# The inner layer of the last chunk: pairs of blocks by seven block products instead of eight

## What was changed

In the last chunk the blocks H are taken in pairs: 2 blocks x 2 halves of the tokens, a 2 x 2 block matrix product over 2 halves of the 512 inputs. The first pair stays plain (48 matmuls of 384 columns). The other seven pairs use seven products of 6 matmuls with sums of weight blocks (GpSimd) and of x blocks (VectorE); three products are copied out of PSUM (`keep3`), the others accumulate on them, and VectorE adds the rest (`sum3`, `add3`). The summed weights are split on the chip for each pair: high parts by ScalarE, low parts by VectorE for pairs 1 and 2 and by GpSimd from pair 3 (the fourth) on. The weights for these pairs are loaded raw from `w1_in` into three sets; only the B units and the first pair use the ring, with four buffers. The last chunk runs in the order `LAST`. The split weights of the second layer and its y share memory with the x blocks, so that part of them is made after the last product; `w_out` of the second layer is loaded after it too, and is scaled by `g_ln` while it is split, now before pair 0 on ScalarE. Pair 0 of the second layer stands before the last three units of 384 columns.

```diff
+NPAIR3 = NF1 // 2
+LAST = [("P", 0), ("P", 1), ("P", 2), ("B", 0), ("P", 3), ("P", 4), ("B", 1), ("P", 5), ("P", 6), ("B", 2), ("P", 7), ("B", 3)]
+PRODUCTS3 = [(S2, T2, 2), (A11, B11, 0), (S1, T1, 1), (S3, T3, 2), (A12, B21, 0), (S4, B22, 1), (A22, T4, 2)]
+L6, L1, L5, L7, L2, L3, L4 = range(7)
+SETS3 = ((0, 1, 2), (3, 4, 5))
+WSET = (None, 0, 1, 2, 0, 1, 0, 1)
+FIRST3 = (3, 0, 1, 2)
+Y3 = [(g, m, half) for g in range(3) for m in range(KC) for half in (1, 0)] + [
+    (3, 0, 1), (3, 1, 1), (3, 2, 1), (3, 0, 0), (3, 1, 0), (3, 2, 0), (3, 3, 1), (3, 3, 0)]
+Y3_AT = {u: n for n, u in enumerate(Y3)}
+Y3_BANKS = (6, 7, 3, 4) * 6 + (6, 7, 0, 1, 2, 4, 6, 7)
+OPEN3 = 5
+BEFORE_PAIR0 = 5
+TILE3 = {(0, 0): 0, (1, 1): 1, (0, 1): 2, (1, 0): 3}
+TILES3 = [(0, 0), (1, 1), (0, 1), (1, 0)]
+RING3 = 4
...
+W2_ORDER = [T2, B11, T1, T3, B21, B22, T4]
+W2_FIRST = 4
...
+            def load_set(p, after):
+                if after is not None:
+                    sp.wait_ge(l_done, l_at(after, L4))
+                s = WSET[p]
+                raw = w3_raw[s][:, 0:4].rearrange("p a k n -> p (a k n)")
+                sp.dma_start(raw, w1_in[:, 2 * p:2 * p + 2].rearrange("p j k n -> p (j k n)")).then_inc(w3_in[s], 16)
...
-            load_w(NM * NC + NW - 1)
-            sp.wait_ge(x_done, len(PARTS) * NP)
-            sp.wait_ge(xc_split, KC * NC + 2 * KC)
+            sp.wait_ge(yb_done, B3)
+            load_set(3, None)
+            load_last(4)
+            load_last(5)
+            load_set(4, 1)
+            load_set(5, 2)
+            for n in range(6, 10):
+                load_last(n)
+            sp.wait_ge(l_done, l_at(3, L4))
             for b, k, f in ((B11, 0, 0), (T1, 0, 1), (B21, 1, 0), (B22, 1, 1)):
-                sp.dma_start(w2_in_raw[:, b], w2_in[:, HK * k:HK * (k + 1), 512 * f:512 * (f + 1)]).then_inc(w2i_in, 16)
+                sp.dma_start(w2_in_raw[b][:], w2_in[:, HK * k:HK * (k + 1), 512 * f:512 * (f + 1)]).then_inc(w2i_in, 16)
             sp.dma_start(gln[:], g_ln).then_inc(gln_in, 16)
-            sp.wait_ge(yb_done, B3)
-            sp.dma_start(w2_out_raw[:], w2_out).then_inc(w2o_in, 16)
...
+            def sum_w3(p):
+                s = WSET[p]
+                a11, a12, a21, a22, s1, s2, s3, s4 = [w3_raw[s][:, n] for n in range(8)]
+                pool.wait_ge(w3_in[s], set_loads(p))
+                pool.tensor_tensor(s1, a21, a22, ALU.add).then_inc(w3_sum, 1)
+                pool.tensor_tensor(s3, a11, a21, ALU.subtract).then_inc(w3_sum, 1)
+                pool.wait_ge(w3_sum, 4 * p - 3)
+                pool.tensor_tensor(s2, s1, a11, ALU.subtract).then_inc(w3_sum, 1)
+                pool.wait_ge(w3_sum, 4 * p - 1)
+                pool.tensor_tensor(s4, a12, s2, ALU.subtract).then_inc(w3_sum, 1)
+            def w3_low(p):
+                s = WSET[p]
+                pool.wait_ge(w3_sum, 4 * p)
+                pool.wait_ge(w3_hi_done, 2 * p - 1)
+                pool.tensor_tensor(w3_lo[s][:, 0:2], w3_raw[s][:, 0:2], w3_hi[s][:, A11:A12 + 1].bitcast(F32), ALU.subtract)\
+                    .then_inc(w3_split, 1)
+                pool.wait_ge(w3_hi_done, 2 * p)
+                pool.tensor_tensor(w3_lo[s][:, 3:8], w3_raw[s][:, 3:8], w3_hi[s][:, A22:S4 + 1].bitcast(F32), ALU.subtract)\
+                    .then_inc(w3_split, 1)
+            sum_w3(1)
+            sum_w3(2)
+            late = None
+            for kind, n in LAST:
+                if late is not None:
+                    g_low(h3_index(late, 2))
+                    g_low(h3_index(late, 3))
+                    late = None
+                if kind == "P":
+                    if n == 5:
+                        sum_w2i()
+                    elif n == 6:
+                        sum_w2i_last()
+                        pool.memset(st[:], -0.5).then_inc(powc_done, 1)
+                    g_low(h3_index(n, 0))
+                    g_low(h3_index(n, 1))
+                    late = n
+                elif n == 0:
+                    sum_w3(3)
+                    w3_low(3)
+                    sum_w3(4)
+                    w3_low(4)
+                elif n == 1:
+                    sum_w3(5)
+                    w3_low(5)
+                    sum_w3(6)
+                    w3_low(6)
+                elif n == 2:
+                    sum_w3(7)
+                    w3_low(7)
+                else:
                     sum_y(0)
-                    y_low(0)
+                    y_low(0, 0)
+                    y_low(0, 1)
...
+            def keep3(p, product):
+                act.wait_ge(l_done, l_at(p, product))
+                if p > 1:
+                    act.wait_ge(l_added, 3 * (p - 1) - (product == L6))
+                act.activation(kept3[:, product], bank[SETS3[p % 2][PRODUCTS3[product][2]]][:, 0:CHL], ACT.Copy).then_inc(l_kept, 1)
...
+            for b in XS_ORDER:
+                xs_high(b)
+            w3_high(1)
...
+            late = None
+            for kind, n in LAST:
+                if late is not None:
+                    g_high(h3_index(late, 2))
+                if kind == "P" and n:
+                    keep3(n, L6)
+                    keep3(n, L1)
+                if late is not None:
+                    g_high(h3_index(late, 3))
+                    late = None
+                if kind == "P":
+                    if n:
+                        keep3(n, L5)
+                    if n == NPAIR3 - 1:
+                        w2i_high(W2_ORDER[W2_FIRST])
+                    tanh(h3_index(n, 0))
+                    if n == 0:
+                        w3_high(2)
+                    tanh(h3_index(n, 1))
+                    g_high(h3_index(n, 0))
+                    tanh(h3_index(n, 2))
+                    g_high(h3_index(n, 1))
+                    tanh(h3_index(n, 3))
+                    late = n
+                elif n == 0:
+                    for i in range(2 * KC):
+                        first_y3(i)
+                        if i == 1:
+                            w3_high(3)
+                        if i == 4:
+                            w3_high(4)
+                elif n == 1:
+                    w3_high(5)
+                    w3_high(6)
+                elif n == 2:
+                    w3_high(7)
+                    for b in W2_ORDER[:W2_FIRST]:
+                        w2i_high(b)
+                else:
+                    y_high(0, 0)
+                    y_high(0, 1)
+                    for b in W2_ORDER[W2_FIRST + 1:]:
+                        w2i_high(b)
+                    y_high(0, 2)
+                    for j in range(NF2):
+                        w2o_high(j)
...
+            def sum3(p, other):
+                dve.wait_ge(l_kept, 3 * (p - 1) + (3 if other == L5 else 2))
+                dve.tensor_tensor(kept3[:, other], kept3[:, other], kept3[:, L1], ALU.add).then_inc(l_sum, 1)
+            def add3(p, q):
+                a, b, c = [bank[x][:, 0:CHL] for x in SETS3[p % 2]]
+                if q == 1:
+                    dve.wait_ge(l_done, l_at(p, L7))
+                    dve.wait_ge(l_sum, 2 * p - 1)
+                    dve.tensor_tensor(kept3[:, 4], c, kept3[:, L5], ALU.add).then_inc(l_added, 1)
+                elif q == 2:
+                    dve.wait_ge(l_done, l_at(p, L3))
+                    dve.wait_ge(l_sum, 2 * p)
+                    dve.tensor_tensor(b, b, kept3[:, L6], ALU.add).then_inc(l_added, 1)
+                else:
+                    dve.wait_ge(l_done, l_at(p, L4))
+                    dve.tensor_tensor(c, c, kept3[:, L1], ALU.add).then_inc(l_added, 1)
...
+                if s == CHUNK_STARTS[NC] - 4:
+                    for b in XS_ORDER[:4]:
+                        xs_low(b)
+                if s == CHUNK_STARTS[NC] - 3:
+                    xs_add()
+                if s == CHUNK_STARTS[NC] - 2:
+                    for b in XS_ORDER[4:]:
+                        xs_low(b)
+                if s == CHUNK_STARTS[NC] - 1:
+                    w3_low(1)
...
+            late = None
+            for kind, n in LAST:
+                if late is not None:
+                    silu(h3_index(late, 3))
+                    late = None
+                if kind == "P":
+                    if n:
+                        sum3(n, L5)
+                        add3(n, 1)
+                        sum3(n, L6)
+                        silu(h3_index(n, 0))
+                        add3(n, 2)
+                        silu(h3_index(n, 1))
+                        add3(n, 3)
+                    else:
+                        silu(h3_index(n, 0))
+                        w3_low(2)
+                        silu(h3_index(n, 1))
+                    silu(h3_index(n, 2))
+                    late = n
+                elif n == 0:
+                    continue
+                elif n == 1:
+                    for i in range(2 * KC):
+                        add_y3(2 * KC + i)
+                elif n == 2:
+                    for i in range(2 * KC):
```

(151 more changed lines are left out.)

351 lines of the change are left out of this document (195 added, 156 removed).

## What the kernel has to compute

```python
# per head: softmax(q k^T / 8, causal) v and a memory read, gated -> x (2304 x 512)
h = x @ w_in                      # _moe_ref:  512 x 2048
g = h * (1.0 / (1.0 + np.exp(-h)))
x = g @ w_out                     #            2048 x 512
h = x @ w_in                      # _moe2_ref: 512 x 1024
...                               # softmax over h, h * softmax, layer norm, g_ln
return ln @ w_out                 #            1024 x 512
```

## The kernel as it stood

| | |
|---|---|
| median of 3 runs | 828.6 us (827.9 to 829.65) |
| the profiled execution, its own time | 829.01 us |
| its span in the trace | 827.2 us |
| PE busy | 799.7 us, 97% |
| DVE, ACT, POOL busy | 536.9, 436.6, 439.8 us |
| granted TensorE clock over the span | 0.988 of full |
| last chunk, first matmul | 489.5 us |

### One profiled run, no edit

How to read it: one execution, slowest core, us unless ns; L and a number is a source line. 1 busy time by engine, 2 the same in 40 slices (tenths; PEclk the granted TensorE clock), 3 DMA queues, 4 the chain that set the end, 5 groups by cost and what they waited for, 6 DMA issues and landing times.

```text
span 827.2 us, 12894 instructions
## 1 busy us (share of the span) xinstructions
PE 799.7 (97%) x4466; PEld 682.2 (82%) x4466; DVE 536.9 (65%) x1016; ACT 436.6 (53%) x953; POOL 439.8 (53%) x455
## 2 busy tenths in 40 slices
PE   5888899999999999999999999999999999999998
PEld 3666788888888888878888889999999888888886
DVE  6889685786965857777675342144439677766673
ACT  5889676665655646656555234325135444444431
POOL 6898477767754546456454314173535545545510
PEclk8889999999999999999999999999999999999999
DMA  6622348668575455364543458333300000000001
GB/s 162 176 80 63 107 163 284 201 213 270 174 255 186 136 186 171 108 205 146 170 144 128 153 156 314 130 123 132 119 22 0 26 26 27 22 17 26 26 13 51
DMA packets 68431, 105.71 MB, mean 128 GB/s; under 512 B 29072, under 2 KB 40336, under 8 KB 68240
## 3 DMA queue, kind: packets, MB, share of 16 engines
q1 hardware_dynamic: 68064, 104.85, 38.7%
q10 hardware_dynamic: 304, 0.05, 0.0%
HBM read 83.38 MB, written 21.50 MB: 127 GB/s over the span
## 4 chain that ended last, share of the span: by engine, by line
PE 87%; DVE 7%; POOL 2%; ACT 1%; issue 1%; SPq 1%; DMA 1%; POOLq 0%; DVEq 0%; ACTq 0%
PE banks L1577 23%; PE banks L1589 22%; PE banks L1732 11%; PE banks L1659 10%; PE banks L1553 6%; PE banks L1526 5%; PE banks L1477 4%; PE banks L1719 2%; DVE pt_lo L1212 2%; PE banks L1483 1%; PE banks L1543 1%; DVE neg_max L1194 1%; POOL prob L740 1%; DMA q_raw<-in_q_t 1%; DVE phi L1161 1%
## 5 line engine op out<-in xcount | busy, mean ns | idle before, releaser
L1589 PE MATMUL banks<-g_hi,wr 128*128 128x512 f32 (+1 forms) x640 | 196.0, 375 | 0.4 <-POOL g_lo L758 0.4
L1589 PEld LDWEIGHTS banks<-g_hi,wr 128*128 128x128 f32 x640 | 118.5, 188 | 15.2 <-POOL g_lo L758 0.8
L1577 PE MATMUL banks<-xc_hi,wr 128*128 128x512 f32 x384 | 130.6, 401 | 0.0
L740 POOL TENSOR_SCALAR prob<-prob,inv_sum,gate_all 128x576 f32<-128x576 f32 (+2 forms) x144 | 106.4, 749 | 40.5 <-DVE inv_sum L1205 40.4
L758 POOL TENSOR_TENSOR g_lo<-gu,g_hi 128x512 fp32r<-128x512 f32 x48 | 63.6, 1326 | 117.5 <-ACT g_hi L936 117.4
L1589 PE MATMUL banks<-g_lo,wr 128*128 128x512 f32 (+1 forms) x320 | 117.6, 367 | 0.0
L894 ACT ACTIVATE pt_hi<-banks 128x512 fp32r<-128x512 f32 x144 | 71.6, 519 | 50.5 <-PE banks L1526 49.0
L1212 DVE TENSOR_TENSOR pt_lo<-banks,pt_hi 128x512 fp32r<-128x512 f32 x144 | 81.7, 585 | 8.0 <-ACT pt_hi L894 7.0
L887 ACT ACTIVATE prob<-banks,neg_max 128x576 f32<-128x576 f32 (+2 forms) x144 | 78.1, 549 | 14.0 <-DVE neg_max L1194 10.3
L1577 PEld LDWEIGHTS banks<-xc_hi,wr 128*128 128x128 f32 x384 | 72.2, 188 | 14.2
L1526 PE MATMUL banks<-ident,prob 128*128 128x128 f32 x400 | 65.4, 287 | 10.7 <-DVE pt_lo L1212 7.2
(11 more groups left out here) (146 smaller groups left out, 1878.5 us busy)
## 6 DMA issues: line engine op xcount, KB each, us to landing
wr<-split_w SPq DMA_DIRECT2D x96, 512.0 KB, 3.5
split_w<-wr SPq DMA_DIRECT2D x32, 512.0 KB, 4.6
k_raw<-in_k_t SPq DMA_DIRECT2D x16, 288.0 KB, 3.1
out<-o SPq DMA_DIRECT2D x18, 256.0 KB, 2.0
q_raw<-in_q_t SPq DMA_DIRECT2D x16, 256.0 KB, 2.8
vm_raw<-in_v_main SPq DMA_DIRECT2D x16, 256.0 KB, 3.4
wr_raw<-in_w_in SPq DMA_DIRECT2D x16, 256.0 KB, 4.0
wr_raw<-in_w_out SPq DMA_DIRECT2D x16, 256.0 KB, 4.0
```

The lines of the kernel that those rows point to most:

```text
L740: pool.tensor_scalar(pr, pr, inv_sum[i % 2][:, columns(t, h)], gate, ALU.mult, ALU.mult).then_inc(prob_done, 1)
L1577: mm = pe.matmul(out_bank, w[:, a, k], x[:, k], start=(i == 0), stop=(i == 3 * KC - 1))
L1589: mm = pe.matmul(out_bank, w[:, a, k], g, start=(i == 0), stop=(i == 11))
```

## A guess before measuring

TensorE was taken as the limit in the last chunk, never waiting, with other engines' work hidden. 7.2 us saved less 3.5 us of stalls gave 3.7 us: 828.6 - 3.7 = 824.9 us, range 821.8 to 829.0.

## Timing with the edit

Slower: a run takes 0.94% more time than it did.

The changed kernel takes 836.51 us (median of five runs, 833.74 to 838.84), against 828.6 us before. The ratio over the executions of both kernels is 1.0094, 95% interval 1.0064 to 1.0124; a further execution of the kernel before took 1048.98 us and is not counted. The changed kernel is slower by 7.9 us. The profiled execution took 837.17 us, with a span of 835.4 us.

A forecast was written before the change was run, and what follows sets the result against it.

The forecast's parts named there:

- The gain: Last chunk's hidden layer: 42 fewer matmuls of 384 columns at 0.170 us take 7.2 us off the path setting the end.
- The start of the chunk: Last chunk's start: VectorE done at 496.5 us, block products begin at 497.7; it just fits, with 1.5 us of stall.
- ScalarE's keeping copies: Last chunk's start: ScalarE's copies of products queue behind VectorE's new work, given 1.5 us of stall.
- The middle: Later in the last chunk: GpSimd's g_lo and two weight sets per back group leave it full but not over, 0.5 us.
- the forecast's strongest way to slower: Every pair: product, keeping copy, sum, product stalls by over 1 us; with the seams TensorE loses 10 us: 831.4 us.
- The seam to the second layer: Between last chunk and second layer: later splits and fewer units behind pair 0 cost 1.5 us.
- The three reasons given: Second layer's start: y and w2 splits follow the last product, reusing its memory; three units, not six, behind pair 0: 1.5 us.
- three stall terms: Stalls of 1.5 us at the last chunk's start, 0.5 us later from GpSimd, 1.5 us before the second layer: 3.5 us.

## Looking back

### Why the prediction was wrong

The forecast was 824.9 us (821.8 to 829.0), faster with a chance of 0.72. Measured were 836.5 us against 828.6.

The main cause: the change takes 7.3 us of matmuls away but makes TensorE lose 14.6 us more. Of these, 4.8 us are lost at the start of the last chunk and 4.1 in pair 7 of the hidden blocks. There VectorE's additions, which free TensorE's banks, come late behind the new sums and low parts in VectorE's queue, and VectorE and GpSimd slow each other. Another 4.4 us are lost at the seam to the second layer, whose preparation now comes after the last product; the last 1.3 us are in pair 6.

- **The gain, 42 matmuls x 0.170 = 7.2 us: right.** (By the starts in the trace a matmul is 0.1733 us; the count of 117 or 118 in 20 us holds also those that reach over an edge of the window.) The kernel before with just 42 of these matmuls left out took 821.29 us against 828.54, 7.25 us less, with TensorE busy throughout the chunk.
- **The start of the chunk, forecast 1.5 us of stall, measured 4.8: the step that failed first.** The prediction added up VectorE's sums and low parts at 1.0 us for 768 columns and compared the end of the sum with the start of pair 1. Both halves failed. The price is 0.95 us alone, but 1.4 to 1.5 us for seven of the twelve, six of them beside GpSimd's sums of weight blocks; with these sums cut to a sixteenth of their columns all but one fell to 0.95 to 0.97 us, the seam got 2.5 us shorter and the kernel took 832.7 us. And the additions of the chunk before, which free TensorE's banks, stand between these operations in VectorE's queue: TensorE stopped for 1.54 and 2.68 us before pair 0, not at pair 1. The prediction had counted these additions as 2.8 us of load and not asked when each must be done. With them ahead of most of the new work (834.1 us) these waits were gone, but pairs 0 to 2 lost 2.6 us, so both the order and the amount count. The stall that the prediction did allow for, ScalarE's keeping copies, did not come here; it showed only in that reordered kernel, as 1.1 us.
- **The middle, forecast 0.5 us, measured 1.3.** GpSimd's sums for the second layer's weights (1024 columns, 2.4 to 2.7 us) ran beside pairs 5 and 6. In pair 5 VectorE's sum of two kept products took 2.10 us instead of 0.56; the SiLUs behind it and ScalarE's splits and tanh behind these came late, and TensorE waited 0.99 us in pair 6 for ScalarE's copy. That this one sum is the whole cause is read from the order of the trace and was not tested alone. The chain of seven products itself, the forecast's strongest way to slower, did not stall in pairs 1 to 5: the kernel did get slower, but not that way.
- **Pair 7: no stall was forecast, 4.1 us were measured.** The prediction did not follow VectorE's queue there. In it, low parts of the second layer's weights stand ahead of the additions; they waited for ScalarE, which had waited for GpSimd's last weight sum (done at 592.4 us). TensorE waited 1.67 and 0.26 us for the additions and lost 1.6 us more at half clock. With the low parts behind the additions the pair took 7.28 us, no loss.
- **The seam to the second layer, forecast 1.5 us, measured 4.4.** The three reasons given were right (splits that can only follow the last product since they reuse its memory, w2's among them, and three units behind pair 0 instead of six), their size was not: 1.7 us ahead of pair 0 and 2.6 us around pair 1, where VectorE still worked off low parts of the output weights, layer norm and additions, so that TensorE waited 2.05 us. With those low parts placed ahead of pair 0's sums, in a gap of 2.7 us, the loss around pair 1 fell to 0.5 us, but the loss ahead of pair 0 grew to 2.3 us, as low parts moved there met GpSimd's sums of y, and pair 0 lost 2.5 us itself, as a copy and an addition that it waits for stood behind the high and low parts of the output weights.
- **The range.** Each stall was taken at its likely size with no room upward; three stall terms that can only grow were summed to 3.5 us, with an upper end of 7.6 us (829.0), and came to 14.6.

With VectorE's order changed at both places, the start of the chunk and from the third back group on, the kernel took 830.07 us against 828.24. So these two orders are worth about 6 us (6.4 by the medians, 5.5 by the ratios to the kernel before), and they alone do not make the change pay. Moving the low parts of the weights from GpSimd to VectorE gave nothing back: with those of pairs 3 to 7 on VectorE it took 837.4 us against 836.5. What the changed kernel would take with VectorE and GpSimd kept apart throughout was not tried; the cut of GpSimd's sums at the start of the chunk is the only place where their effect on each other was tested.

The chain from VectorE in pair 7, as the trace of the changed kernel has it (GpSimd's sum, ScalarE's high parts, VectorE's low part, then the addition):

```profile
591.63 0.73 POOL L998 TENSOR_TENSOR w_raw<-w_raw 128x256 f32<-128x256 f32 x1
```

```profile
592.40 1.28 ACT L1166 ACTIVATE w_hi<-w_raw 128x1280 fp32r<-128x1280 f32 x1 [3.50 <-POOL w_raw L998]
593.58 3.88 ACT L1248 ACTIVATE w_first<-w_in_raw 128x1024 fp32r<-128x1024 f32 x4
```

```profile
594.65 3.15 DVE L1632 TENSOR_TENSOR w_in_lo<-w_in_raw,w_first 128x1024 fp32r<-128x1024 f32 x1 [3.57 <-ACT w_first L1248]
597.73 0.55 DVE L1552 SCALAR_TENSOR_TENSOR x_t<-banks,x_t 128x384 f32<-128x384 f32 x1
```

The low part was held up for 3.57 us and then took 3.15 us, where 1.21 us is normal; the addition of 0.55 us behind it had nothing to do with either.

### What to carry to other kernels

Where TensorE is busy without a gap, a change that trades matmuls for work on other engines is priced by their queues: for each operation that frees a bank or feeds a product, ask what stands ahead of it in its engine's queue and what that waits for, at each seam, and not whether the engine's total fits. Price VectorE's operations on two SBUF inputs with GpSimd running beside them. If buffers are shared so that the next stage's preparation can only begin when this stage ends, count that preparation as exposed.

### What the runs showed of the hardware

VectorE and GpSimd slow each other where both read SBUF. A GpSimd sum of 256 columns took 0.73 us alone, 1.45 us beside VectorE's 768-column sums and 1.72 us beside its 1024-column ones; VectorE's sum of 384 columns took 0.56 us alone and 2.10 us beside GpSimd's 1024-column sums. Within pair 6 the same SiLU took 0.54 us with its second input in PSUM and 1.81 us with it in SBUF:

```profile
582.31 2.59 POOL L948 TENSOR_TENSOR w_in_raw<-w_in_raw,w_in_raw 128x1024 f32<-128x1024 f32 x1
```

```profile
582.57 0.54 DVE L1531 SCALAR_TENSOR_TENSOR gu<-th,banks 128x384 f32<-128x384 f32 x1
...
583.50 1.81 DVE L1531 SCALAR_TENSOR_TENSOR gu<-th,kept 128x384 f32<-128x384 f32 x1
```

The Trainium skill says so in "SBUF — State Buffer", section "Who interferes with whom": a VectorE instruction with two SBUF inputs contends with a GpSimd instruction that reads SBUF, one with at most one SBUF input does not (outside VectorE's two-port modes), and the ports that the two engines share are an exclusive lock. The traces agree: the 0.54 and the 1.81 us above both ran beside the GpSimd sum shown, and the slow one ended at 585.31 us, 0.4 us after that sum (584.90).

The granted clock can fall after short waits. In the changed kernel it went to 0.50 between 604 and 606 us, after TensorE had waited 1.67 and 0.26 us; its matmuls of 384 columns then took 0.32 us each instead of 0.17. With the start of the chunk reordered, waits of 1.67 and 0.29 us in pair 7 brought no drop, and the pair took 9.79 us instead of 11.35: the drop cost 1.6 us. The start of the chunk shows the same price: behind a wait of 2.68 us without a drop the last four units took 16.46 us, and behind one of 2.66 us with a drop 18.03 us, the code being the same. So a drop doesn't follow each time. That may be part of why the changed kernel's five times spread over 5.1 us, but this is not shown: of the kernel before, nine executions spread over 1.7 us and seven others over 3.6. The Trainium skill, in "TensorE: Matmul & The Clock Gate", Part 1, names the levels 1.2 and 2.4 GHz and says that activity releases the throttle; the two levels agree with the 0.50 and 1.00 of the trace.

```profile
602.00:604.00 2.00, 1.74 (x9) 1.41 (x9) 1.07 (x2) 0.49 (x1) 0.00 (x0) 0.87 0.00 0
604.00:606.00 2.00, 2.00 (x8) 2.00 (x7) 0.30 (x1) 0.82 (x2) 0.00 (x0) 0.50 0.00 0
606.00:608.00 2.00, 2.00 (x11) 2.00 (x10) 1.17 (x3) 0.61 (x1) 0.00 (x0) 0.78 0.00 0
```
